# Second dense layer of eight experts as seven chained products of quarters

**Profiler page.** The page is one execution under the profiler, slowest core; times in us unless marked ns, Lnnn a source line. Parts: engine busy times, 40 slices in busy tenths (PEclk is TensorE's granted clock), DMA queues, the critical chain, the costliest instruction groups (busy, mean ns, idle before and its releaser), DMA issues.

```text
span 2022.7 us, 46297 instructions
## 1 busy us (share of the span) xinstructions
PE 1977.6 (98%) x19498; PEld 1436.0 (71%) x19498; DVE 1208.6 (60%) x1733; ACT 729.2 (36%) x1214; POOL 298.0 (15%) x261
## 2 busy tenths in 40 slices
PE   7999998999999999999999999999999999899998
PEld 6888865667777777767677777677777776577675
DVE  6888866657566555655565565566555555644433
ACT  5666433323333333332333333333333333222221
POOL 0663435202001100200020020002000000221110
PEclk9999999999999999999999999999999999899999
DMA  7233221032333234234322433432245541731700
GB/s 211 62 71 71 96 97 59 24 121 77 112 127 139 80 118 159 90 112 137 122 97 84 165 108 121 139 121 97 82 167 175 219 166 69 301 129 37 285 19 8
DMA packets 122187, 236.39 MB, mean 117 GB/s; under 512 B 62326, under 2 KB 64758, under 8 KB 120704
## 3 DMA queue, kind: packets, MB, share of 16 engines
q1 hardware_dynamic: 107712, 161.46, 23.2%
q10 hardware_dynamic: 10272, 62.53, 9.1%
q0 software_dynamic: 4000, 9.45, 1.4%
HBM read 183.99 MB, written 53.08 MB: 117 GB/s over the span
## 4 chain that ended last, share of the span: by engine, by line
PE 89%; issue 3%; POOL 2%; DVE 2%; DMA 1%; SPq 1%; ACT 1%; POOLq 0%; DVEq 0%
PE ps L896 34%; PE ps L869 29%; PE ps L1062 6%; PE ps L1046 4%; PE ps L773 3%; PE ps L788 3%; PE ps L1048 2%; PE ps L832 2%; PE ps L752 2%; POOL arena L647 1%; POOL arena L641 1%; PE ps L761 1%; DMA arena<-in_moe_w_dram 1%; DMA arena<-in_k_dram 1%; PE ps L737 1%
## 5 line engine op out<-in xcount | busy, mean ns | idle before, releaser
L896 PE MATMUL ps<-arena 128*128 128x512 f16 x3456 | 794.2, 379 | 8.4 <-DVE arena L1573 8.4
L869 PEld LDWEIGHTS ps<-arena 128*128 128x128 f16 x10584 | 613.7, 98 | 62.7 <-issue 2.6
L869 PE MATMUL ps<-arena 128*128 128x128 f16 x10584 | 634.0, 219 | 2.7 <-issue 2.1
L896 PEld LDWEIGHTS ps<-arena 128*128 128x128 f16 x3456 | 328.5, 98 | 350.9 <-DVE arena L1573 8.9
L1199 ACT ACTIVATE arena<-arena 128x512 f16<-128x512 f32 x189 | 119.1, 630 | 505.1 <-DVE arena L1580 505.1
L1467 DVE SCALAR_TENSOR_TENSOR arena<-arena,wsc 128x1024 f16<-128x1024 f32 x145 | 191.6, 1344 | 65.5 <-ACT arena L1126 62.0
L1580 DVE SCALAR_TENSOR_TENSOR arena<-ps,arena 128x512 f32<-128x512 f32 x189 | 130.6, 691 | 142.0 <-PE ps L869 141.8
L581 POOL PARTITION_ALL_REDUCE wm<-wg x32 | 13.0, 408 | 1119.3 <-DVE wg L1444 954.6
L1586 DVE SCALAR_TENSOR_TENSOR arena<-arena 128x512 f16<-128x512 f32 x189 | 134.4, 724 | 51.3 <-ACT arena L1199 46.8
L1444 DVE TENSOR_REDUCE wg<-arena 128x1 f32<-128x1024 f32 x128 | 147.1, 1210 | 29.8 <-DMA arena<-in_moe_w_dram 25.1
L1191 ACT ACTIVATE arena<-ps 128x512 f32<-128x512 f32 x189 | 110.0, 591 | 139.6 <-PE ps L869 139.6
(11 more groups left out here) (219 smaller groups left out, 1899.7 us busy)
## 6 DMA issues: line engine op xcount, KB each, us to landing
arena<-in_moe_w_dram SPq DMA_DIRECT2D x32, 2048.0 KB, 9.2
arena<-x_sums ACTq DMA_DIRECT2D x63, 896.0 KB, 4.9
split_weights<-arena SPq DMA_DIRECT2D x64, 512.0 KB, 3.2
arena<-split_weights SPq DMA_DIRECT2D x8, 4096.0 KB
arena<-in_q_dram SPq DMA_DIRECT2D x16, 288.0 KB, 3.6
arena<-in_k_dram SPq DMA_DIRECT2D x16, 288.0 KB, 3.9
arena<-in_v_dram SPq DMA_DIRECT2D x2, 2304.0 KB, 12.8
x_sums<-arena ACTq DMA_DIRECT2D x3, 1536.0 KB, 5.3
```

What stands on the lines that cost most here:

```text
L869: last = pe.matmul(o[:, 128 * a:128 * a + 128], wq[slot][:, k, sw, c, 128 * a:128 * a + 128], xb[:, blk % 3, at:at + 128], start=(a == 0 a ...
L896: last = pe.matmul(ps[:, Y_PS + tt, :], hbuf[:, odd, sh, tt, f, :], w2[slot][:, sw, D * f:D * f + D], start=(f == 0 and (sh, sw) == (0, 0) ...
```

**Old kernel.**

| | before |
|---|---|
| median of 3 runs | 2024.82 us (2022.37 to 2026.01) |
| the profiled execution's own time | 2024.73 us |
| its span in the profile | 2022.7 us |
| PE busy over the span | 1977.6 us (98%) |
| DVE, ACT, POOL busy over the span | 1208.6 us (60%), 729.2 us (36%), 298.0 us (15%) |
| DMA | 236.39 MB, mean 117 GB/s |
| stretch 800 to 1000 us: PE, DVE, ACT, POOL busy | 197.90, 115.04, 67.53, 12.14 us |
| chain of waits, share of line 896 (second layer), line 869 (first layer as products) | 34%, 29% |

**Computes.**

```python
x = attn_out.transpose(0, 2, 1, 3).reshape(2304, 512)
P = np.exp(logits - logits.max())            # then 8 Sinkhorn rounds
for e in range(8):
    h = np.maximum(x @ w1[e], 0.0)           # 512 -> 1024
    ye = h @ w2[e]                           # 1024 -> 512
    out += P[:, e:e + 1] * ye
# second mixture: each row goes to its one best expert of 8
```

**Change tried.** The second layer of experts 1 to 7 is computed as seven products of quarters as well (rows in two tiles, output columns in two halves, the contraction of 1024 in two halves of 512). Each is 12 matmuls of 256 columns. POOL forms four sums of hidden quarters for each block (`token_sums`); ACT and DVE cut all seven operands into high and low parts (`high`, `low`, 128x512 each); DVE reads out seven 128x256 results for each block (`add_product`). Products of the two layers alternate one by one. The weights w2 of an expert are cut in seven pieces and not four, after four sums on POOL, and the jobs that prepare weights are spread over other steps. To make room in SBUF the accumulator holds two blocks; each block's 512 KB are stored to DRAM and loaded again for the next expert, by DMAs that ACT issues. The core of the diff:

```diff
-HDX = 20
+HDX = 22
...
+        XB_B, SUM_B, SLOT_B = 3 * 2 * XB_COLS, 7 * 4 * 512, 2 * 2 * 7 * 2 * 1024
+        RAW_B, STAGE_B, ACC_B, H_B, ROW_B = 4 * WCOLS, 2 * 2 * 2 * 1024, 2 * BT * D * 4, 2 * 4 * FC * BLK, 2 * 4 * D
...
+        wq2 = [view(O_SLOT + SLOT_B * u + SLOT_B // 2, 7 * 2 * 1024, f16)
+               .rearrange("p (k s c f) -> p k s c f", k=7, s=2, c=4) for u in range(2)]
...
+        acc = view(O_ACC, 2 * BT * D, f32).rearrange("p (u t d) -> p u t d", u=2, t=BT)
+        hq = view(O_H, 7 * 2 * 512, f16).rearrange("p (k s n) -> p k s n", k=7, s=2)
...
-            n, k = 4 * e, 19 * e
+            n, k = 4 * e, 22 * e
...
-            return [(n, k, 7, "A", e + 1, 0, 0), (n + 1, k + 7, 4, "A", e + 1, 1, 3),
-                    (n + 2, k + 11, 4, "B", e, 0, 5), (n + 3, k + 15, 4, "B", e, 1, 7)]
+            return [(n, k, 7, "A", e + 1, 0, 2), (n + 1, k + 7, 7, "A", e + 1, 1, 12),
+                    (n + 2, k + 14, 4, "B", e, 0, 22), (n + 3, k + 18, 4, "B", e, 1, 30)]
...
+        HI_AT = {7: {2: (0,), 3: (1, 2), 5: (3, 4), 6: (5,), 7: (6,)}, 4: {2: (0,), 3: (1,), 5: (2, 3)}}
+        LO_AT = {7: {3: (0, 1), 4: (2,), 5: (3,), 6: (4,), 7: (5, 6)}, 4: {3: (0, 1), 5: (2, 3)}}
+        TSUM_AT = {3: (0, 1), 4: (2, 3)}
...
-        ORDER = {0: (1, 5), 1: (2, 6), 2: (3, 7), 3: (4,)}
+        ORDER = {0: (1, 5), 1: (6, 2), 2: (7, 3), 3: (4,)}
+        ORDER2 = {0: (1, 2), 1: (6, 5), 2: (7, 3), 3: (4,)}
+        P_TURN = {1: 1, 5: 2, 6: 3, 2: 4, 7: 5, 3: 6, 4: 7}
+        Q_TURN = {1: 1, 2: 2, 6: 3, 5: 4, 7: 5, 3: 6, 4: 7}
+        HQ = {"S1": 0, "S2": 1, "S3": 2, "S4": 3, "A11": 4, "A12": 5, "A22": 6}
+        HQ_TURN = {"A11": 1, "A12": 2, "S1": 3, "S3": 4, "S2": 5, "S4": 6, "A22": 7}
+        PRODUCTS2 = {1: ("A11", 0), 2: ("A12", 2), 5: ("S1", 3), 6: ("S2", 5), 7: ("S3", 4), 3: ("S4", 1), 4: ("A22", 6)}
...
+        Y2_CHAIN, Y2_CROSSED, Y2_SINGLE = ps[:, 4, 0:256], ps[:, 5, 0:256], ps[:, 5, 256:512]
+        Y2 = {1: Y2_CHAIN, 6: Y2_CHAIN, 7: Y2_CHAIN, 4: Y2_CHAIN, 5: Y2_CROSSED, 3: Y2_CROSSED, 2: Y2_SINGLE}
+        Y2_TO = {1: (0, 0), 2: (0, 0), 5: (1, 1), 6: (0, 1), 7: (1, 1), 3: (0, 1), 4: (1, 0)}
...
+            def token_sums(n, odd):
+                a11, a12, a22 = (sum_of(name, odd) for name in ("A11", "A12", "A22"))
+                pool.tensor_tensor(s1, a22, s3, ALU.add)\
...
+                pool.tensor_tensor(s3, a11, s3, ALU.subtract)\
...
+                pool.tensor_tensor(a11, a11, s1, ALU.subtract)\
...
+                pool.tensor_tensor(a12, a12, a11, ALU.add)\
...
+            def product2(e, blk, ub, q, slot):
+                n = ub - NB
+                name, k = PRODUCTS2[q]
+                if q == 1:
+                    if blk == 0:
+                        pe.wait_ge(wlo_done, a_pieces(e, 1))
+                    if isinstance(n, int) and n == 0:
+                        pe.wait_ge(yacc_done, NT)
+                    else:
+                        pe.wait_ge(q_read, 7 * n)
+                if q in (5, 6, 7, 3, 4):
+                    pe.wait_ge(q_read, 7 * n + Q_TURN[{5: 2, 6: 1, 7: 6, 3: 5, 4: 7}[q]])
+                pe.wait_ge(part_lo, 7 * n + HQ_TURN[name])
+                o = Y2[q]
+                m = 0
+                for c in range(4):
+                    for sh, sw in ((0, 0), (0, 1), (1, 0)):
+                        last = pe.matmul(o, hq[:, HQ[name], sh, 128 * c:128 * c + 128], wq2[slot][:, k, sw, c, :],
+                                         start=(m == 0 and q in (1, 2)), stop=(m == 11), skip_group_check=True)
+                        m += 1
+                last.then_inc(q_done, 1)
...
+                            todo = list(ORDER2[k]) if strassen(e) else []
+                            between = (lambda: product2(e, blk, ub, todo.pop(0), par)) if len(todo) == 2 else None
                             if blk < NB - 1:
-                                hidden_step(e, blk + 1, ub + 1, k, par, 1 - odd)
+                                hidden_step(e, blk + 1, ub + 1, k, par, 1 - odd, between)
                             elif not end:
-                                hidden_step(e + 1, 0, ub + 1, k, 1 - par, 1 - odd)
+                                hidden_step(e + 1, 0, ub + 1, k, 1 - par, 1 - odd, between)
...
+                            if not strassen(e):
+                                output(blk, k, odd)
+                            else:
+                                for q in todo:
+                                    product2(e, blk, ub, q, par)
...
+            def high(n, name, odd):
+                if name[0] == "A":
+                    act.wait_ge(relu_done, 3 * n + {"A11": 1, "A22": 2, "A12": 3}[name])
+                else:
+                    act.wait_ge(sum_done, 4 * n + {"S1": 1, "S3": 2, "S2": 3, "S4": 4}[name])
+                q = {"A11": 1, "A12": 2, "S1": 5, "S2": 6, "S3": 7, "S4": 3, "A22": 4}[name]
+                if due(n):
+                    act.wait_ge(q_done, 7 * (n - 1) + Q_TURN[q])
+                elif name == "A11":
+                    act.wait_ge(y_done, BT * (NB - 1))
+                elif name == "S1":
+                    act.wait_ge(y_done, NT)
+                act.activation(hq[:, HQ[name], 0, :], sum_of(name, odd), ACT.Copy)\
+                   .then_inc(part_hi, 1)
...
+            def store_acc(blk, ub, odd):
+                if isinstance(ub, int) and ub <= NB:
+                    act.wait_ge(yacc_done, BT * ub)
+                else:
+                    act.wait_ge(q_read, 7 * (ub - NB))
+                act.dma_start(x1_v[(blk - 1) % NB], acc[:, 1 - odd, :, :]).then_inc(acc_out[1 - odd], 16)
+
+            def load_acc(c, par, blk, odd, final):
+
+                act.wait_ge(acc_out[1 - odd], 16 * (NB * c + (NB * par + blk - 1) // 2 + 1))
+                if final:
+                    act.wait_ge(f_tr, BT * blk)
+                    act.wait_ge(norm_done, BT * blk)
+                act.dma_start(acc[:, 1 - odd, :, :], x1_v[(blk + 1) % NB]).then_inc(acc_in[1 - odd], 16)
...
+            def low(n, name, odd):
+                dve.wait_ge(part_hi, 7 * n + HQ_TURN[name])
+                dve.tensor_tensor(hq[:, HQ[name], 1, :], sum_of(name, odd), hq[:, HQ[name], 0, :], ALU.subtract)\
+                   .then_inc(part_lo, 1)
...
+            def add_product(c, par, blk, q):
+                e, odd = 2 * c + par, (par + blk) % 2
+                n = NB * (e - 1) + blk
+                if q == 1:
+                    if blk == 0:
+                        gate_weights(e, par)
+                    dve.wait_ge(acc_in[odd], 16 * (NB * c + (NB * par + blk - NB) // 2 + 1))
+                    if isinstance(e, int) and e == 1:
+                        for tt in range(BT):
+                            j = BT * blk + tt
+                            dve.tensor_scalar(acc[:, odd, tt, :], acc[:, odd, tt, :], P[:, j, 0:1], None, ALU.mult)\
+                               .then_inc(resc_done, 1)
+                        dve.wait_ge(resc_done, BT * blk + BT)
+                if q in (2, 7, 3):
+                    dve.wait_ge(q_read, 7 * n + Q_TURN[{2: 1, 7: 5, 3: 6}[q]])
+                dve.wait_ge(q_done, 7 * n + Q_TURN[q])
+                tt, d = Y2_TO[q]
+                j = BT * blk + tt
+                to = acc[:, odd, tt, 256 * d:256 * d + 256]
+                dve.scalar_tensor_tensor(out=to, in0=Y2[q], scalar=wt[:, j:j + 1], in1=to, op0=ALU.mult, op1=ALU.add)\
+                   .then_inc(q_read, 1)
...
+            def products_joined(c, par, blk, k, behind, ahead, job):
+                n, odd = NB * (2 * c + par - 1) + blk, (par + blk) % 2
+                if k == 0:
+                    weight_job(*job)
+                    if behind:
+                        low(n, "S1", odd)
+                        low(n, "S3", odd)
+                        add_product(c, par, blk, 1)
+                        low(n, "S2", odd)
                 if k == 1:
-                    join(ub, 0, 3, single, 1)
-                    joined_lo(ub, 0, 1, 0, 0, odd)
+                    if behind:
+                        add_product(c, par, blk, 2)
+                        low(n, "S4", odd)
+                        low(n, "A22", odd)
+                    weight_job(*job)
+                    if ahead:
+                        join(n + 1, 0, 1 - odd)
+                    if behind:
+                        add_product(c, par, blk, 6)
+                    if ahead:
+                        low(n + 1, "A11", 1 - odd)
+                    if behind:
+                        add_product(c, par, blk, 5)
                 if k == 2:
-                    join(ub, 2, 5, crossed, 3)
-                    join(ub, 1, 6, chain, 2)
+                    weight_job(*job)
+                    if ahead:
+                        join(n + 1, 1, 1 - odd)
+                        join(n + 1, 2, 1 - odd)
+                    if behind:
+                        add_product(c, par, blk, 7)
+                    if ahead:
```

(143 more changed lines are left out.)

392 lines of the change are left out of this document (189 added, 203 removed).

**After the run.** Slower: a run takes 21.9% more time than it did.

The kernel became slower: 2466.88 us (median of 4 runs, 2460.35 to 2475.82) against 2024.3 us (4 runs beside it). The ratio is 1.219, with a 95% interval from 1.2149 to 1.223. The profiled span is 2464.4 us against 2022.7 us, and TensorE's mean granted clock 0.921 against 0.989.

What follows compares the result with a forecast made beforehand. TensorE was taken as the bound where the change acts: 2024.8 - 75 us of matmuls + 32 us (25 us of stalls, some 7 us at the switch into expert 1 and in the last block) = 1982 us, range 1954 to 2024 us.

Steps and rivals of the forecast that it cites:

- TensorE bounds the kernel where the change acts: Experts 1 to 7: matmuls of both layers follow with hardly a gap; 1.19 us less per block, 75 us over 63 blocks.
- The four token sums cost POOL 5.3 us per block: Experts' blocks: a chain of sums on POOL, 5.3 us; second sum's operand ready only shortly before its product's turn.
- DVE needs 15.8 us of an 18.5 us block: Experts' blocks: DVE's work grows from about 11.5 to 15.8 us in strict order, sometimes holding TensorE back.
- Stalls of 0.4 us per block: Experts 1 to 7: TensorE's stalls taken as 0.4 us per block, 25 us in all.
- The strongest way to the other side: DVE's order, sums and reloaded accumulator miss every block's turn by over 1.3 us: 20 us blocks, about 2045 us; slower 0.17.

Runs made afterwards that it cites:

- Without the switch: The changed kernel with the maximum over all partitions in the experts' weight jobs replaced by a plain POOL tensor_scalar; 2218.07 us, ratio 1.098 to the kernel before.

**Why the prediction was wrong.**

Forecast: 1982 us, in a range of 1954 to 2024 us. Measured: 2466.88 us against 2024.3 us.

The token sums behind it then hold up ACT's ordered reads, DVE's low parts and so TensorE: in three of the nine blocks of experts 1 to 6 the third product of the second layer starts 9 to 15 us late. With the maximum replaced by a plain operation alone the kernel took 2218.07 us: 249 of the 443 us are this. With the maximum kept and the token sums cut to 8 of 512 columns it still took 2365.78 us, and with both edits 2147.68 us, so the switch is worth 218 us also where the sums are nearly free; with DVE freed of waiting for the maximum it took 2458.39 us, so it is the queue of POOL.

Point by point:

- TensorE bounds the kernel where the change acts, and the change saves 1.19 us of matmuls per block, 75 us: right as far as it goes. In the kernel after 12 matmuls of the new form take 1.31 us at best in the chain of waits, as forecast. The saving was lost in waits, TensorE's idle time rising from 45 to 445 us; after a long one it also ran at half the granted clock for a while (2.74 us for the same 12), and over the span the mean granted clock fell from 0.989 to 0.921.
- The four token sums cost POOL 5.3 us per block, and the second sum's operand is ready shortly before its product's turn: this step failed. The durations were about right (1.27 us when alone, 1.49 us on average). What was put at nothing is the operation that stands ahead of the sums in POOL's order: the maximum with its switch, up to 13.4 us, worth 249 us in the run without it. The sum meant is also the third that POOL makes, and even with no switch it was 6.5 us from the start of the first sum to the end of that operand's low part in the block looked at. The kernel before had the hint: its chain of waits in the stage of the Sinkhorn rounds, where POOL alternates between all-reduces and plain sums too, has these pieces before and after the all-reduce at 297.96 us (start us, us, what):

```profile
292.35 5.61 issue
298.47 7.10 issue
```

  In the experts they lay off TensorE's path then, since nothing on POOL was needed soon; the change put such a thing there.
- DVE needs 15.8 us of an 18.5 us block: too small. Without the switch it was busy for 776 of 1000 us (500 to 1500 us) at 22.97 us per block, 17.8 us, nearly the whole of TensorE's 18.5. Low parts took 1.00 us on average and not 0.75, weight cuts about 1.5 and not 1.38, because POOL now runs beside them: in the kernel after a low part takes 0.69 us without a POOL operation beside it and 1.37 us with one, a weight cut 1.28 and 1.79 us. With the switch away and the sums cut to 8 columns DVE was busy for 727 of 1000 us at 21.97 us per block, 16.0 us, near the forecast.
- Stalls of 0.4 us per block, the term of the sum that carries all this: the measured blocks took 26.96 us against an ideal 18.5, thus 8.5 us; without the switch 22.97 us, thus 4.5 us.
- The strongest way to the other side, a missed turn of over 1.3 us in every block and 2045 us, named the right kind of harm (ordered work of several engines) but sized it as an overrun of busy time in every block; the hidden switch in POOL's queue is up to ten times that, in three blocks of nine.

Of the 194 us left without the switch, sums of 8 columns took away 70 us (2147.68 us). On top of the kernel without the switch, letting the first product of a block start without the last read-out (2234.02 us), and with that also moving the weight sums behind the token sums (2228.34 us), only moved the wait to another product. The cause of the last 123 us stays open. TensorE's waits there are for DVE (63.5 us for read-outs of the second layer, 36.6 us for low parts, 29.3 us for read-outs of the first), which speaks for DVE's strictly ordered work, though at 16.0 of 18.5 us per block it is no longer full; DVE's waits for weights from DRAM, 47.8 us in that run, are a rival that no run separates.

**What to carry to other kernels.**

Before putting short, urgent work on an engine, look at what already stands in its queue, and price that by the time from the last instruction before it to the first after it, not by its recorded duration: idle time that ends with "issue" on POOL around a library operation is such a price. See also whether the switch can run ahead of the wait: where the switching entry stood before it, the maximum came 0.14 us after its input and not 6 us, and the late products were about 5 us less late; no run tried this for all experts. When several in-order engines pass a block on to each other, one late operand stops reads that don't need it, so add up the whole chain from the last input to the operand's last part, and not each engine's busy time. When an engine comes near the bound's time per block, taking away one wait moves it to the next.

**What the runs showed of the hardware.**

- Switching POOL between the maximum over partitions and plain operations took 5.6 to 6.1 us from the switching entry to the maximum (the 16 maxima of experts 2 to 5 of the kernel after, where the entry stood behind the wait) and 6.7 to 7.7 us from the entry to the first plain operation (26 of the 28 cases in experts 1 to 7; the last two took 10.4 and 15.6 us), around a record of 0.39 us. Where the entry ran ahead of the wait, the maximum started 0.14 us after its input (9 cases).
- A low part on DVE (two inputs from SBUF, 128x512) took 0.69 us in the 272 cases in which no operation of POOL ran beside it, and 1.37 us on average, up to 2.85 us, in the 169 in which one did (all of the kernel after, worked out from the overlaps in its trace). The Trainium skill's SBUF — State Buffer, section "SBUF: two separate sides", says that DVE with two SBUF inputs and POOL take turns at one port pair under an exclusive lock; the trace agrees, with low parts lengthened by up to 2.2 us, about a POOL operation's length. A weight cut (two inputs from SBUF, 128x1024) took 1.28 us in 105 cases without a POOL operation beside it and 1.79 us on average in 61 with one. A read-out of the second layer (one input from PSUM, one from SBUF) took 0.48 us either way (113 of 441 beside POOL).
- After a stop of 11.63 us TensorE came back at a granted clock of 0.50: 24 matmuls took 2.74 us, against 1.50 us at a granted clock of 1.00 before the stop.
